# Weight parts stored once and reloaded split, blocks of 512, 512, 512, 384, 384 tokens, and u prepared two slices ahead

**Trace summary.** The page is one execution under the profiler, slowest core; times in us unless marked ns, Lnnn a source line. Parts: engine busy times, 40 slices in busy tenths (PEclk is TensorE's granted clock), DMA queues, the critical chain, the costliest instruction groups (busy, mean ns, idle before and its releaser), DMA issues.

```text
span 1248.0 us, 16880 instructions
## 1 busy us (share of the span) xinstructions
PE 1167.3 (94%) x6084; PEld 966.3 (77%) x6084; DVE 757.2 (61%) x1474; ACT 587.3 (47%) x1190; POOL 158.1 (13%) x214
## 2 busy tenths in 40 slices
PE   5986999999989999999979999999989999999797
PEld 4774887788868887788858887788768888879695
DVE  6886565756576566656675666565564454466564
ACT  5883354544454445444534546444533343354444
POOL 2451011202020021203110112121100000000000
PEclk9996999999999999899989999999999999999999
DMA  6232423333233415243333313321333333245553
GB/s 158 71 87 60 123 70 105 96 88 105 79 88 110 114 53 135 65 115 95 96 95 103 105 36 111 88 85 52 110 104 108 93 93 107 71 143 152 152 153 101
DMA packets 210273, 123.94 MB, mean 99 GB/s; under 512 B 65488, under 2 KB 188368, under 8 KB 210192
## 3 DMA queue, kind: packets, MB, share of 16 engines
q1 hardware_dynamic: 207600, 118.15, 34.2%
q10 hardware_dynamic: 2592, 4.72, 1.0%
HBM read 118.04 MB, written 4.79 MB: 98 GB/s over the span
## 4 chain that ended last, share of the span: by engine, by line
PE 74%; DVE 10%; ACT 7%; DMA 5%; issue 2%; SPq 1%; POOL 0%; ACTq 0%; DVEq 0%
PE psum L583 44%; PE psum L633 16%; PE psum L452 3%; PE psum L403 3%; DMA raw_wo<-in_moe_w_out 3%; DMA raw_gv<-in_moe_w_val 2%; DVE wo_sp L558 2%; PE psum L339 2%; PE psum L340 2%; PE psum L338 2%; DVE gv_sp L546 1%; DVE u_sp L617 1%; ACT gv_sp L540 1%; ACT q_t L286 1%; PE psum L342 1%
## 5 line engine op out<-in xcount | busy, mean ns | idle before, releaser
L583 PE MATMUL psum<-xs,gv_sp 128*128 128x512 f32 (+1 forms) x2880 | 636.9, 375 | 9.4 <-DVE xs L516 6.7
L583 PEld LDWEIGHTS psum<-xs,gv_sp 128*128 128x128 f32 x2880 | 493.7, 189 | 100.0 <-issue 7.8
L633 PE MATMUL psum<-wo_sp,u_sp 128*128 128x512 f32 x648 | 163.0, 406 | 24.5 <-DVE u_sp L617 23.9
L633 PE MATMUL psum<-u_sp,wo_sp 128*128 128x512 f32 (+1 forms) x720 | 165.4, 382 | 18.0 <-DVE u_sp L617 15.4
L546 DVE TENSOR_TENSOR gv_sp<-raw_gv,gv_sp 128x1024 fp32r<-128x1024 f32 x120 | 154.4, 1287 | 38.1 <-ACT gv_sp L540 37.5
L633 PEld LDWEIGHTS psum<-wo_sp,u_sp 128*128 128x128 f32 x648 | 121.8, 193 | 59.0 <-DVE wo_sp L558 22.2
L388 POOL TENSOR_SCALAR probs<-probs,rden 128x128 f32<-128x128 f32 (+4 forms) x140 | 80.3, 593 | 675.4 <-DVE rden L381 675.4
L540 ACT ACTIVATE gv_sp<-raw_gv 128x1024 fp32r<-128x1024 f32 x120 | 126.5, 1054 | 73.0 <-PE psum L583 46.2
L633 PEld LDWEIGHTS psum<-u_sp,wo_sp 128*128 128x128 f32 x720 | 125.7, 192 | 44.2 <-issue 9.7
L554 ACT ACTIVATE wo_sp<-raw_wo 128x512 fp32r<-128x512 f32 x120 | 75.5, 629 | 169.0 <-PE psum L633 135.0
L365 DVE CUSTOM_DVE_ANT_0 probs<-psum,cum_bc 128x128 f32<-128x128 f32 (+4 forms) x140 | 67.1, 482 | 142.7 <-PE psum L342 122.3
(11 more groups left out here) (81 smaller groups left out, 1012.1 us busy)
## 6 DMA issues: line engine op xcount, KB each, us to landing
raw_gv<-in_moe_w_gate SPq DMA_DIRECT2D x120, 256.0 KB, 3.1
raw_gv<-in_moe_w_val SPq DMA_DIRECT2D x120, 256.0 KB, 3.5
raw_wo<-in_moe_w_out SPq DMA_DIRECT2D x120, 256.0 KB, 2.8
cum_bc<-cum_scratch SPq DMA_DIRECT2D x32, 288.0 KB, 4.2
out<-u_all ACTq DMA_DIRECT2D x18, 256.0 KB, 2.0
q_raw<-in_q SPq DMA_DIRECT2D x32, 128.0 KB, 2.5
k_raw<-in_k SPq DMA_DIRECT2D x32, 128.0 KB, 2.4
v_raw<-in_v SPq DMA_DIRECT2D x32, 128.0 KB, 2.4
```

Source lines behind the costliest of these rows:

```text
L583: mm = nc.tensor.matmul(psum[:, bank, 0:n], gv_sp[i % 2][:, ww, a, c, :], xs[:, xx, c, 0:n], start=c == 0 and j == 0, stop=c == KT - 1 and ...
L633: mm = nc.tensor.matmul(o, lhs, rhs, start=f == 0 and j == 0, stop=f == FT - 1 and j == 2)
```

**Starting point.**

| | before |
|---|---|
| median of 3 runs | 1249.43 us |
| lowest, highest | 1244.57, 1250.64 us |
| profiled execution | 1249.88 us, its span 1248.0 us |
| TensorE matmuls busy | 1167.3 us (94% of the span) |
| VectorE busy | 757.2 us (61%) |
| ScalarE busy | 587.3 us (47%) |
| GpSimd busy | 158.1 us (13%) |
| chain that ended last | PE 74%, DVE 10%, ACT 7%, DMA 5%, issue 2% |
| moved by DMA | 123.94 MB, 99 GB/s over the span |

**Computes.**

```python
B, H, S, D = 4, 8, 576, 64          # 2304 tokens, d_model 512, d_ff 1536
cum = cumsum(maximum(s, 0))
scores = q @ k.T / sqrt(D)
scores = where(causal, -1e9, scores + minimum(-(cum[:, None] - cum[None, :]), 0))
x = softmax(scores) @ v             # heads side by side: 2304 x 512
xn = x / sqrt(mean(x * x) + 1e-6) * rms_g
g = xn @ w_gate
y = (g * sigmoid(g) * (xn @ w_val)) @ w_out
g2 = y @ w2_gate
out = (g2 * sigmoid(g2) * (y @ w2_val)) @ w2_out
```

**Change tried.** The first block (units 0 and 1) still loads and splits the weights, and SyncE's queue also writes both parts of each slice to scratch in DRAM, 1 MB for a gate and value slice and 512 KB for a down slice. From the second block on, GpSimd's queue loads the parts, 512 KB in one transfer, straight into the buffers that TensorE reads, and the splits fall away there. The blocks become 512, 512, 512, 384 and 384 tokens. The split of u and of the down weights moves two slices ahead, with three buffers for u and four for the down weights; the room comes from a shorter ring of x and one buffer of `x_n`.

```diff
-    BLOCKS = (TOKENS + T - 1) // T
-    RING = 2 * S
+    SIZES = (T, T, T, T - P, T - P)
+    BEGIN = tuple(sum(SIZES[:b]) for b in range(len(SIZES)))
+    BLOCKS = len(SIZES)
+    FLY = 2 * FT
+    WO_RING = 4
...
     GA, GB = CUT * P, S - CUT * P
+
+    RING = GA + 2 * GB
...
-        return min(T, TOKENS - blk * T)
+        return SIZES[blk]
+
+    def place(b, g):
+
+        return (GA + GB * (b % 2), GB) if g else (0, GA)
...
-        u_sp = [sb(f"u_sp{i}", [P, 2, T], F32R) for i in range(2)]
+        u_sp = [sb(f"u_sp{i}", [P, 2, T], F32R) for i in range(3)]
...
-        wo_sp = [sb(f"wo_sp{i}", [P, 2, DM], F32R) for i in range(2)]
-        x_n = [sb(f"x_n{i}", [P, T]) for i in range(2)]
+        wo_sp = [sb(f"wo_sp{i}", [P, 2, DM], F32R) for i in range(WO_RING)]
+        x_n = sb("x_n", [P, T])
...
+        def store_gv(sp, i):
+            sp.wait_ge(gv_lo_done, i + 1)
+            sp.dma_start(pre_gv[i // FT, i % FT, :, :, :, :, :], gv_sp[i % 2][:, :, :, :, :].bitcast(FP32)).then_inc(gv_stored[i % 2], 16)
+
+        def load_gv_parts(pool, i, a):
+
+            pool.wait_ge(v_ready if a else g_ready, i - 1)
+            if i < FLY + 2 and a == 0:
+                pool.wait_ge(gv_stored[i % 2], FT * 16)
+            pool.dma_start(gv_sp[i % 2][:, a, :, :, :], pre_gv[(i // FT) % 2, i % FT, :, a, :, :, :]).then_inc(gv_in[i % 2][a], 16)
+
...
+        def store_wo(sp, i):
+            sp.wait_ge(wo_lo_done, i + 1)
+            sp.dma_start(pre_wo[i // FT, i % FT, :, :, :], wo_sp[i % WO_RING][:, :, :].bitcast(FP32)
+                         ).then_inc(wo_stored[i % WO_RING], 16)
+
+        def load_wo_parts(pool, i):
+            wait_down(pool, i - WO_RING)
+            if i < FLY + WO_RING:
+                pool.wait_ge(wo_stored[i % WO_RING], FLY // WO_RING * 16)
+            pool.dma_start(wo_sp[i % WO_RING][:, :, :], pre_wo[(i // FT) % 2, i % FT, :, :, :]
+                           ).then_inc(wo_in[i % WO_RING], 16)
...
                 act.wait_ge(v_ready, i - 1)
-            nc.scalar.activation(gv_sp[i % 2][:, HI, :, :, :].rearrange(flat), raw_gv[i % 2][:, :, :, :].rearrange(flat), ACT.Copy
+                act.wait_ge(gv_stored[i % 2], (i // 2) * 16)
+            nc.scalar.activation(gv_sp[i % 2][:, :, HI, :, :].rearrange(flat), raw_gv[i % 2][:, :, :, :].rearrange(flat), ACT.Copy
                                  ).then_inc(gv_hi_done, 1)
 
...
         def act_wo(act, i):
             act.wait_ge(wo_loaded[i % 2], (i // 2 + 1) * 16)
-            if i >= 2:
-                wait_down(act, i - 2)
-            nc.scalar.activation(wo_sp[i % 2][:, HI, :], raw_wo[i % 2][:, :], ACT.Copy).then_inc(wo_hi_done, 1)
+            if i >= WO_RING:
+                wait_down(act, i - WO_RING)
+                act.wait_ge(wo_stored[i % WO_RING], (i // WO_RING) * 16)
+            nc.scalar.activation(wo_sp[i % WO_RING][:, HI, :], raw_wo[i % 2][:, :], ACT.Copy).then_inc(wo_hi_done, 1)
...
         def pe_gate_val(pe, w, f, a):
             blk, m = divmod(w, 2)
             i, n, bank = w * FT + f, block_tokens(blk), 2 * (f % 2) + a
-            if a == 0:
+            if i >= FLY:
+                pe.wait_ge(gv_in[i % 2][a], ((i - FLY) // 2 + 1) * 16)
+            elif a == 0:
...
-            if i >= 2:
-                wait_down(act, i - 2)
-            nc.scalar.activation(u_sp[i % 2][:, HI, 0:n], u_all[:, f, 0:n], ACT.Copy).then_inc(u_hi_done, 1)
+            if i >= 3:
+                wait_down(act, i - 3)
+            nc.scalar.activation(u_sp[i % 3][:, HI, 0:n], u_all[:, f, 0:n], ACT.Copy).then_inc(u_hi_done, 1)
...
         def pe_down(pe, w, f):
             blk, m = divmod(w, 2)
             i, n = w * FT + f, block_tokens(blk)
-            pe.wait_ge(wo_lo_done, i + 1)
+            if i >= FLY:
+                pe.wait_ge(wo_in[i % WO_RING], ((i - FLY) // WO_RING + 1) * 16)
+            else:
+                pe.wait_ge(wo_lo_done, i + 1)
...
@@ -712,16 +767,20 @@
                 for slot in range(SLOTS):
                     f, i = slot // 2, w * FT
                     if slot < SLOTS_A:
-                        if slot % 2 == 0 and f + 2 < FT:
-                            load_gv(sp, i + f + 2)
-                        if slot in (9, 11):
+                        if w < 2 and slot % 2 == 0:
+                            if f + 2 < FT:
+                                load_gv(sp, i + f + 2)
+                            store_gv(sp, i + f)
+                        if w < 2 and slot in (9, 11):
                             load_wo(sp, i + (slot - 9) // 2)
                     else:
                         f = slot - SLOTS_A
-                        if f + 2 < FT:
-                            load_wo(sp, i + f + 2)
-                        if slot in (25, 27) and w + 1 < UNITS:
-                            load_gv(sp, i + FT + (slot - 25) // 2)
+                        if w < 2:
+                            if f + 2 < FT:
+                                load_wo(sp, i + f + 2)
+                            store_wo(sp, i + f)
+                        if w == 0 and slot in (25, 27):
+                            load_gv(sp, FT + (slot - 25) // 2)
...
+            for w in range(UNITS):
+                for slot in range(SLOTS):
+                    n, j = att_at(w, slot)
+                    if n is not None and j == 1 and n % 2 == 0 and n % H:
+                        pool_sq(pool, n // 2 - 1)
+                    if n is not None and j == 7:
+                        if n + 1 < HEADS:
+                            pool_norm(pool, n + 1)
+                        if n % 2 == 1 and n + 1 < HEADS:
+                            pool_v(pool, n // 2 + 1)
+                    ended = att_ended(w, slot)
+                    if ended is not None and ended % H == H - 1:
+                        pool_sq(pool, ended // 2)
+                    f, i = slot // 2, w * FT
+                    if slot < SLOTS_A:
+                        if w and i + f + 2 < UNITS * FT and (w >= 2 or f + 2 >= FT):
+                            load_gv_parts(pool, i + f + 2, slot % 2)
+                        if w >= 2 and slot % 2 == 1 and f < WO_RING:
+                            load_wo_parts(pool, i + f)
+                    else:
+                        f = slot - SLOTS_A
+                        if w >= 2 and f + WO_RING < FT:
+                            load_wo_parts(pool, i + f + WO_RING)
...
@@ -841,9 +914,10 @@
                         f = slot - SLOTS_A
                         if f == 0:
                             dve_u(dve, w, FT - 1)
-                        if f + 1 < FT:
-                            dve_wo(dve, i + f + 1)
-                            dve_u_lo(dve, w, f + 1)
+                        if w < 2 and f + 2 < FT:
+                            dve_wo(dve, i + f + 2)
+                        if f + 2 < FT:
...
@@ -863,13 +937,14 @@
                             if qkt_of(n):
                                 dve_qkt(dve, qkt_of(n), m % 2)
                     if slot < SLOTS_A:
-                        if slot % 2 == 0 and 1 <= slot // 2 < FT - 1:
+                        if w < 2 and slot % 2 == 0 and 1 <= slot // 2 < FT - 1:
                             dve_gv(dve, i + slot // 2 + 1)
-                        if slot == SLOTS_A - 1:
-                            dve_wo(dve, i)
-                            dve_u_lo(dve, w, 0)
+                        if w < 2 and slot >= SLOTS_A - 2:
+                            dve_wo(dve, i + slot - SLOTS_A + 2)
+                        if slot >= SLOTS_A - 2:
+                            dve_u_lo(dve, w, slot - SLOTS_A + 2)
                     else:
-                        if slot in (29, 32) and w + 1 < UNITS:
+                        if w == 0 and slot in (29, 32):
                             dve_gv(dve, i + FT + (slot - 29) // 3)
...
@@ -927,9 +1002,10 @@
                             act_tanh(act, w, f)
                     else:
                         f = slot - SLOTS_A
-                        if f + 1 < FT:
-                            act_wo(act, i + f + 1)
-                            act_u(act, w, f + 1)
+                        if w < 2 and f + 2 < FT:
+                            act_wo(act, i + f + 2)
+                        if f + 2 < FT:
+                            act_u(act, w, f + 2)
...
-                    if slot < SLOTS_A and slot % 2 == 0 and 1 <= slot // 2 < FT - 1:
+                    if w < 2 and slot < SLOTS_A and slot % 2 == 0 and 1 <= slot // 2 < FT - 1:
                         act_gv(act, i + slot // 2 + 1)
...
-                    if slot == SLOTS_A - 2:
-                        act_wo(act, i)
-                    if slot == SLOTS_A - 1:
-                        act_u(act, w, 0)
-                    if slot in (28, 31) and w + 1 < UNITS:
+                    if w < 2 and slot in (SLOTS_A - 2, SLOTS_A - 1):
+                        act_wo(act, i + slot - SLOTS_A + 2)
+                    if slot in (SLOTS_A - 2, SLOTS_A - 1):
```

(96 more changed lines are left out.)

**Predicted.** The prediction took TensorE's own stream to bound blocks 0 to 3, and weight loads and splits the last block. Gains of 17 and about 12 us, less 3 given back, made -26 us: 1224 us, range 1210 to 1254 us.

**Effect.** Faster: a run takes 3.7% less time than it did.

The changed kernel takes 1201.89 us (median of 4 runs, 1201.42 to 1202.80) against 1249.72 us for the kernel before (1244.57 to 1250.64): a ratio of 0.9626, 95% interval 0.9599 to 0.9653, or 48 us less.

The account below looks back on a forecast made before the run.

Parts of the forecast that it names:

- in blocks 0 to 3 TensorE's own stream is the bound: Blocks 0 to 3: TensorE's matmuls, 0.227 us each without a gap, set the time; 196.2 us for block 3.
- TensorE waits about 27 of the 39.4 us for the split of u, of which about 12 go away: Outside the last block: u two slices ahead and VectorE freed of weight splits take away about 12 us of waits.
- The sum of the last two blocks, -17 us: Last two blocks: two of 384 tokens at 0.178 us a matmul need 305 us, where they took 322; removes 17 us.
- The feared other side: Last four units: GpSimd's loads land late or sustain only about 200 GB/s, ending near 1296 us; slower overall had chance 0.15.
- The 3 us put down for small costs: Small boundary costs of a 384 block, and stores in the first block, give 3 us back.

**Why the forecast had the way right and half of the gain.**

The forecast was 26 us less: 17 from the new sizes of the last two blocks, 12 from shorter waits of TensorE for the split of u, and 3 given back for small costs. Measured were 48 us less, 1201.9 us, below the range of 1210 to 1254 us.

The main cause of the 48 us is in the down phases of the first three blocks, whose sum fell from 283 to 247 us: TensorE hardly stalls there any more (idle 27.9 us before, 4.4 after), and its clock no longer drops behind a stall (busy 255.5 us before, 243.0 after). The new block sizes give most of the rest.

The step "in blocks 0 to 3 TensorE's own stream is the bound" holds for the gate and value phases (88 to 89 us in units 1 to 4, before and after) and not for the down phases, where attention's matmuls run too. Such a phase takes 36 to 47 us after the change, and took 42 to 51 before.

The step that failed is the term "TensorE waits about 27 of the 39.4 us for the split of u, of which about 12 go away". It was mis-sized: 36 us went. First, all the waits for u went (25.7 us of them in the first three blocks by the trace), where less than half were forecast. Second, a stall can cost more than its length. Behind a stretch in which TensorE was busy for 0.19 of 2.80 us its granted clock was 0.50 for the next 5.5 us, the 1.2 GHz level, and 24 matmuls behind a stall of 3.14 us took 8.52 us in place of 5.7. This came behind four of the eight stalls of over 2.5 us. The wait list shows none of that, since the slow matmuls count as busy; the clock row and the mean time of the same matmuls do. Of the 36 us, 23.5 are idle time and 12.5 are busy time of the same matmuls, some 10 of them the slow clock (an estimate from the granted clock of the six phases, 0.93 to 1.00).

Nor was the reason the one the prediction gave, u made two slices ahead together with VectorE freed of the weight splits. Each was taken back alone, and then both:

- with u split one slice ahead but all the rest of the change the kernel takes 1201.1 us, no more than the 1201.9 us of the change: the second slice of lead gives nothing beside the stored weights;
- with the weights loaded raw and split in every block the kernel takes 1206.4 us: the relief, for which all the stores and loads of parts were made, is worth about 4.5 us beside the lead;
- with both taken back (the down weights still split two slices ahead, in four buffers) it takes 1209.6 us, where the new block sizes alone on the kernel before take 1237.1 us.

What starts five of the eight long stalls is GpSimd. While it runs the split of v and the squares of x, a VectorE split of 0.68 us takes 1.88 to 2.99 us. With that GpSimd work cut to a fraction in the kernel before (the low part of v for one tile of five, 16 of 576 columns of the squares, the waits kept), these five are gone and the time falls by 24 us to 1224.3 us. The Trainium skill, "SBUF — State Buffer", section "SBUF: two separate sides", says that VectorE instructions with two SBUF inputs and GpSimd instructions that read SBUF exclude each other for a whole instruction. The trace agrees: the split of the down weights that began 0.23 us after GpSimd's split of v took 2.98 us, and it ended behind the first square too. The change had a part against this that the prediction passed over: the squares come in pieces of 256 and 320 columns, for the new ring of x. That alone gives 11 us in the kernel before (1235.5 us, ratio 0.9917).

The other three long stalls, of 2.5 us each, start at VectorE's reciprocal for the norm of the next block, which takes 3.35 us and stands in front of the splits. Neither less GpSimd work nor the pieces remove them; in the changed kernel the reciprocal is as long, and the 60 matmuls around it run without a gap:

```profile
621.69 3.35 DVE L524 RECIPROCAL rinv<-rinv 128x512 f32<-128x512 f32 x1 [1.31 <-ACT rinv L518]
```
```profile
619.56 13.87 PE L688 MATMUL psum<-wo_sp,u_sp 128*128 128x512 f32 x60
```

Some 13 us are left between the kernel before with pieces and the down weights two ahead (down phases 267.9 us) and the changed kernel with no stores and u one ahead (254.7 us). They lie in 9.4 us of idle and 3.9 us of busy time of TensorE: the first still has the three stalls behind the reciprocal, with the slow clock behind two of them, and the second has no stall over 1.5 us. The likeliest cause is the buffers, two of u and three of the down weights against three and four: ScalarE's waits for a free one fall from 126 to 6 us, so the splits stand ready before VectorE is held. A third buffer of u alone was not tried, and the ring of x and the layout of the gate and value parts differ as well, so this part is argued from the waits and not shown.

The sum of the last two blocks, -17 us, was about right: 324.4 to 309.8 us, with 0.175 us a matmul of 384 columns where 0.178 was estimated. The sizes do it: alone they bring these blocks to 313.5 us and the kernel 12 us down (ratio 0.9894), and the changed kernel with all weights loaded raw takes 307.1 us there, no more than with the stored parts. The sizes matter more with the stores: with four blocks of 512 and one of 256 the changed kernel takes 1227.7 us, 26 us more, since a slice of 1 MB then has only 3.07 us of matmuls to hide behind and takes 4.05.

The feared other side, transfers that are too slow, did not come about: the last two blocks move 243 GB/s, and TensorE waits 4.3 us for the parts. In the changed kernel this is near the edge, as the run with four blocks of 512 and one of 256 shows. There the landings that TensorE waited for took 5.4 to 7.5 us from their issue, while the DMA engines were 94% busy at 302 GB/s; whether the two buffers or the engines set that time is not shown.

The 3 us put down for small costs agree with the 3.1 us by which the gate and value phases of the first three blocks grew, but this is luck: without the stores they grew by 3.9 us, so the stores are not shown to cost it, and the blocks of 384 come later.

**What to carry over.**

A wait list gives the length of a stall, not always its price: look at the granted clock and at the mean time of the same matmuls behind it. When an instruction takes three or four times its median, see what the engine beside it was running, here GpSimd, before giving the late engine more lead or less work. Judge a change of many parts by taking parts back in pairs, since two remedies for one stall each look worthless beside the other, and look last at what all the variants share.

**What the hardware showed unexpectedly.**

- VectorE instructions with two SBUF inputs were held by GpSimd's, over more than one of them: 2.98 us for an instruction of 0.68 us, while a split of v (1.56 us) and a square (1.14 us) ran one behind the other. With the squares in pieces the longest was 1.89 us, and VectorE and GpSimd took turns.
- One stretch of 2.80 us with 0.19 us of TensorE work was followed by 5.5 us at the 1.2 GHz level. Behind a stall of 1.26 us 24 matmuls took 5.72 us, and behind one of 3.14 us they took 5.70 us in one place and 8.52 us in another, so the length of the stall alone does not tell.
- A load of 512 KB from GpSimd's queue took a median of 4.9 us to landing, against 3.1 and 3.5 us for raw loads of 256 KB from SyncE's.
